# Attention and two feed-forward layers on one core: weight splits between GpSimd and VectorE, and the order of the first loads

**Profiler page.** One profiled execution on the slowest core, in us unless ns is written; L12 is line 12 of the kernel. 1 busy time (PEld: TensorE's weight loads), 2 busy tenths in 40 slices (PEclk: granted clock), 3 DMA queues, 4 the chain that ended last, 5 costly groups with the idle time before them and its releaser, 6 DMA issues.

```text
span 509.0 us, 11657 instructions
## 1 busy us (share of the span) xinstructions
PE 492.9 (97%) x4073; PEld 435.2 (86%) x4073; DVE 356.7 (70%) x1046; ACT 215.2 (42%) x578; POOL 216.8 (43%) x300
## 2 busy tenths in 40 slices
PE   5899999989999999999999999999999999999995
PEld 4677777979898999989999899998899998999993
DVE  3899999766643688745888448885478864588842
ACT  4989999636533322224222342223422233322222
POOL 5889998513322233325333243333433332433333
PEclk9999999999999999999999999999999999999999
DMA  8788998165000300021000210002010002100021
GB/s 267 233 267 289 289 300 255 44 230 224 3 0 1 124 1 1 1 63 62 0 0 0 62 62 0 0 0 62 0 62 0 0 6 56 62 2 1 1 63 65
DMA packets 22285, 40.18 MB, mean 79 GB/s; under 512 B 3024, under 2 KB 4432, under 8 KB 22240
## 3 DMA queue, kind: packets, MB, share of 16 engines
q1 hardware_dynamic: 21728, 39.51, 24.1%
q0 software_dynamic: 512, 0.08, 0.1%
HBM read 30.85 MB, written 8.74 MB: 78 GB/s over the span
## 4 chain that ended last, share of the span: by engine, by line
PE 90%; POOL 3%; DVE 2%; SPq 2%; DMA 1%; issue 1%; ACT 0%; DVEq 0%
PE bank L1086 13%; PE bank L1088 13%; PE bank L1191 13%; PE bank L1192 13%; PE bank L1190 13%; PE bank L1087 13%; PE both L1145 4%; PE bank L1119 4%; PE bank L1107 3%; POOL probs L452 2%; DMA bias_after<-in_base 1%; DVE wout_l L737 1%; SPq L311 0%; SPq L309 0%; POOL bias_late L445 0%
## 5 line engine op out<-in xcount | busy, mean ns | idle before, releaser
L498 POOL TENSOR_TENSOR g_hl<-g_tmp,g_hl 128x384 fp32r<-128x384 f32 x96 | 119.7, 1247 | 268.6 <-ACT g_hl L640 254.4
L634 ACT ACTIVATE g_tmp<-g_tmp 128x384 f32<-128x384 f32 x96 | 50.4, 524 | 211.3 <-DVE g_tmp L903 211.3
L1086 PE MATMUL bank<-xt_h,win_h 128*128 128x384 f32 x384 | 130.1, 339 | 0.3 <-DVE win_l L737 0.3
L1088 PE MATMUL bank<-xt_h,win_l 128*128 128x384 f32 x384 | 129.5, 337 | 0.0
L1087 PE MATMUL bank<-xt_l,win_h 128*128 128x384 f32 x384 | 129.0, 336 | 0.0
L1190 PE MATMUL bank<-wout_h,g_hl 128*128 128x512 f32 x288 | 112.7, 391 | 1.6 <-DVE xt_all L784 1.6
L1192 PE MATMUL bank<-wout_h,g_hl 128*128 128x512 f32 x288 | 113.7, 395 | 0.0
L1191 PE MATMUL bank<-wout_l,g_hl 128*128 128x512 f32 x288 | 113.5, 394 | 0.0
L903 DVE TENSOR_SCALAR g_tmp<-bank 128x384 f32<-128x384 f32 x96 | 52.9, 551 | 69.1 <-PE bank L1088 64.9
L814 DVE CUSTOM_DVE_ANT_0 both<-x_rows_sb,gates 128x512 f32<-128x512 f32 x90 | 96.6, 1114 | 0.0
L908 DVE TENSOR_TENSOR g_tmp<-bank,g_tmp 128x384 f32<-128x384 f32 x96 | 53.5, 558 | 51.3 <-ACT g_tmp L634 51.2
(11 more groups left out here) (80 smaller groups left out, 500.7 us busy)
## 6 DMA issues: line engine op xcount, KB each, us to landing
shifted_v<-in_v SPq DMA_DIRECT2D x19, 256.0 KB, 3.5
v_sb<-in_v SPq DMA_DIRECT2D x18, 256.0 KB, 4.0
q_sb<-in_q SPq DMA_DIRECT2D x17, 256.0 KB, 4.2
k_sb<-in_k SPq DMA_DIRECT2D x17, 256.0 KB, 5.0
x_rows<-x_rows_sb SPq DMA_DIRECT2D x5, 769.5 KB, 5.7
out<-x_rows_sb SPq DMA_DIRECT2D x5, 768.0 KB, 3.6
gates<-in_gs_rows SPq DMA_DIRECT2D x3, 768.0 KB, 12.6
win_raw<-in_w_in SPq DMA_DIRECT2D x8, 256.0 KB, 5.2
```

What stands on the lines that cost most here:

```text
L498: nc.gpsimd.tensor_tensor(g_hl[:, f % 4, 1, :], g_tmp[:, f % 2, :], g_hl[:, f % 4, 0, :].bitcast(F32), ALU.subtract).then_inc(s["g_lo"], 1)
L1086: pe.matmul(dst, ah, bh, start=(i == 0), stop=False)
L1088: last = pe.matmul(dst, al, bh, start=False, stop=end)
```

**Timings so far.**

- median of 3 runs: 513.91 us (511.16 to 514.22)
- profiled execution: 510.72 us, span 509.0 us
- TensorE busy (PE): 492.9 us, 97% of the span
- VectorE, ScalarE, GpSimd busy (DVE, ACT, POOL): 356.7, 215.2, 216.8 us
- chain that ended last, by engine: PE 90%, POOL 3%, DVE 2%, load queue (SPq) 2%, DMA 1%
- GpSimd's subtraction in a dense step (L498), mean: 1247 ns

**Task.**

```python
# attention: 4 batches, 8 heads, 576 rows, head size 64, window 128
scores = scale * np.matmul(q, k.transpose(0, 1, 3, 2))
scores = np.where(mask, scores + slopes[h] * (-abs(rel)), -1e9)   # slopes[h] = 2.0 ** -(h + 1)
attn = softmax(scores)
x = (attn @ v)                        # as 2304 rows of 512
# dense layer: 512 -> 2048 -> 512
h = x @ w_in
g = np.where(h >= 1, h, np.where(h <= -1, 0.0, (h + 1) ** 2 / 4))
x = g @ w_out
# experts: rows with x @ w_skip > 0 go through one of 8 experts, the others pass
out = x.copy()
out[do_compute] = xc + gate_w * (relu(xc @ w1[e]) @ w2[e])
```

**Patch.** Blocks 4 to 9 of the weights get their lower part on GpSimd, between its subtractions of the dense steps; VectorE keeps blocks 10 and 11. In the last woven step VectorE copies the mixed rows before its maximum, and ScalarE rounds block 10 before its own copy of that step. TensorE waits for all copies of mixed rows (`xt_copied`) behind the second-layer products of steps 0 and 1 instead of ahead of them.

At the begin, two blocks of zeros stand ahead of the keys, so that tile 0 has one matmul of 192 columns where it had three of 64. The keys of tiles 0 and 1 are loaded from ScalarE's queue. Only the first head of each bias table is loaded; the others are made from it by doubling (1, 2, 4 heads), for the first table by ScalarE (heads 1 to 3) and GpSimd (4 to 7). Of the constants, the identity comes first and the rest behind tile 5.

```diff
-    base = np.empty((P, KINDS, 2, KW), np.float32)
+    base = np.empty((P, KINDS, KW), np.float32)
...
-        k_sb, _, place = at("k_sb", [P, N // HQ, KD, HQ], F32, A_KEEP)
+        k_sb, _, place = at("k_sb", [P, BLOCKS + N // HQ, KD, HQ], F32, A_KEEP)
...
+        DOUBLES = (1, 2, 4)
+        BIAS_AFTER = {2 + len(DOUBLES) * i + n: (SEAM + i, n) for i in range(2) for n in range(len(DOUBLES))}
+        BIAS_AT = {0: -2, 1: 1, SEAM: 4, SEAM + 1: 7}
...
+        POOL_BLOCKS = WOVEN[BEGUN - 1][0]
...
         # sync
-            load_scored(0, 0, PAIRS, "qk_first")
-            sp.dma_start(bias_start[:, 0, 0:2, :], base_d[:, 0, :, :]).then_inc(s["base_first"], 16)
-            load_scored(0, PAIRS, KD, "qk_in0")
-            load_tile(1)
-            sp.dma_start(bias_late[:, 0, 0:2, :], base_d[:, 2, :, :]).then_inc(s["base_rest"], 16)
-            sp.dma_start(cst[:, :], cst_d).then_inc(s["cst_in"], 16)
+            load_queries(sp, 0, 0, PAIRS, "qk_first")
+            sp.dma_start(bias_start[:, 0, 0, :], base_d[:, 0, :]).then_inc(s["base_first"], 16)
+            load_queries(sp, 0, PAIRS, KD, "qk_in0")
+            sp.dma_start(bias_late[:, 0, 0, :], base_d[:, 2, :]).then_inc(s["base_rest"], 16)
+            load_queries(sp, 1, 0, KD, "qk_in1")
+            sp.dma_start(cst[:, 0:P], cst_d[:, 0:P]).then_inc(s["cst_in"], 16)
...
-            sp.dma_start(bias_late[:, 1, 0:2, :], base_d[:, 3, :, :]).then_inc(s["base_seam"], 16)
-            sp.dma_start(bias_after[:, 0, 0:2, :], base_d[:, 1, :, :]).then_inc(s["base_seam"], 16)
+            sp.dma_start(bias_late[:, 1, 0, :], base_d[:, 3, :]).then_inc(s["base_seam"], 16)
+            sp.dma_start(bias_after[:, 0, 0, :], base_d[:, 1, :]).then_inc(s["base_seam"], 16)
...
             load_tile(5)
+            sp.dma_start(cst[:, P:], cst_d[:, P:]).then_inc(s["cst_rest"], 16)
...
         # gpsimd
-            def slopes(t, lo, hi):
-                for h in range(lo, hi):
-                    nc.gpsimd.tensor_scalar(bias(t, h), bias(t, h % 2), 2.0 ** (h % 2 - h), 1.0, ALU.mult, ALU.mult).then_inc(s["bias_done"], 1)
+            def slopes(t, n):
+                h = DOUBLES[n]
+                if n > 0:
+                    pool.wait_ge(s["bias_done"], BIAS_AT[t] + n)
+                nc.gpsimd.tensor_scalar(bias(t, h, 2 * h), bias(t, 0, h), 2.0 ** -h, 1.0, ALU.mult, ALU.mult).then_inc(s["bias_done"], 1)
...
-            pool.wait_ge(s["base_first"], 16)
-            slopes(0, 2, H)
+            pool.wait_ge(s["bias_act"], 2)
+            nc.gpsimd.tensor_scalar(bias(0, HG, H), bias(0, 0, HG), 2.0 ** -HG, 1.0, ALU.mult, ALU.mult).then_inc(s["bias_done"], 1)
...
             for f in range(NF):
                 g_lower(0, f)
+                for b in WOVEN.get(f, ()):
+                    if b < POOL_BLOCKS:
+                        early_split(b, True)
...
         # scalar
+            load_keys(act, 0, 0, PAIRS, "qk_first")
+            load_keys(act, 0, PAIRS, KD, "qk_in0")
+            load_keys(act, 1, 0, KD, "qk_in1")
+            act.wait_ge(s["base_first"], 16)
+            for n in range(2):
+                h = DOUBLES[n]
+                after(act, s["bias_act"], n)
+                nc.scalar.activation(bias(0, h, 2 * h), bias(0, 0, h), ACT.Copy, scale=2.0 ** -h).then_inc(s["bias_act"], 1)
...
+                if f == BEGUN - 1:
+                    w_upper(WOVEN[f][0])
                 g_upper(0, f)
-                for b in WOVEN[f]:
+                for b in WOVEN[f][f == BEGUN - 1:]:
                     w_upper(b)
...
         # vector
+            nc.vector.memset(k_sb[:, 0:BLOCKS, :, :], 0.0).then_inc(s["no_keys"], 1)
...
             for i in range(NG):
-                if i == 1:
-                    dve.wait_ge(s["cst_in"], 16)
+                if i == 2 * SEAM:
+                    dve.wait_ge(s["cst_rest"], 16)
                     nc.vector.tensor_copy(upper[:, :], cst[:, P:2 * P]).then_inc(s["const_done"], 1)
...
                 if f < T_BACK:
                     turned_out(NG - T_BACK + f)
-                greater(0, f)
+                    greater(0, f)
                 mixed_out(NG - PV_BACK + f)
-                for b in WOVEN[f - 1] if f else ():
-                    w_lower(b)
+            greater(0, BEGUN - 1)
             for b in WOVEN[BEGUN - 1]:
                 w_lower(b)
...
         # tensor
-                            for b, n in ((0, 1), (1, 1), (2, 1)) if t == 0 else ((0, KW // HQ),):
-                                first = max(b0 + b, 0)
-                                end = pe.matmul(dst[:, b:b + n, :], q_sb[row, t, pair, HQ * qh:HQ * qh + HQ], k_sb[row, first:first + n, pair, :],
-                                                start=True, stop=True)
+                            end = pe.matmul(dst, q_sb[row, t, pair, HQ * qh:HQ * qh + HQ], k_sb[row, b:b + KB, pair, :], start=True, stop=True)
...
-            pe.wait_ge(s["xt_copied"], NG)
             pe.wait_ge(s["rest_in"], 32)
             pe.wait_ge(s["const_done"], 1)
             for f in range(BEGUN - LAG):
                 for j in range(TPC):
                     second_product(0, f, j)
+            pe.wait_ge(s["xt_copied"], NG)
             dense(0, None, BEGUN)
```

More of the change, by code:

```diff
@@ L36 @@
 QUADS = 4
+BLOCKS = P // HQ
 SIDE = (0, 1, 1, 0)
@@ L70, in constants @@
         seen = (q >= k) & (q - k < WIN) & (k >= q // S * S)
-        base[:, kind, 0] = np.where(seen, -4.0 * (q - k), MASKED)
-        base[:, kind, 1] = base[:, kind, 0] / 2.0
+        base[:, kind] = np.where(seen, -4.0 * (q - k), MASKED)
     thr = np.broadcast_to(CAP * np.arange(NCAP), (E, NCAP))
@@ L187, in probs_of, with bias @@
             return probs[:, g % PZ, h // 2, :, h % 2, :]
-        def bias(t, h):
+        def bias(t, lo, hi):
             kind = kind_of(t)
-            return bias_late[:, kind % 2, h, :] if kind > 1 else (bias_start, bias_after)[kind][:, 0, h, :]
+            return bias_late[:, kind % 2, lo:hi, :] if kind > 1 else (bias_start, bias_after)[kind][:, 0, lo:hi, :]
         PIECE = 2048
@@ L245, in build @@
         RANKS = TURNED[1][:, 0:(TPC + 1) * E]
-        names = """eps_set first_upper dve_passed pool_passed cst_in rest_in const_done empties
+        names = """no_keys bias_act cst_rest eps_set first_upper dve_passed pool_passed cst_in rest_in const_done empties
             qk_in0 qk_in1 qk_in2 qk_in3 qk_in4 qk_in5 qk_in6 qk_in7 qk_first v_in0 v_in1 v_in2 v_in3 u_in0 u_in1 u_in2 u_in3 base_first base_rest base_seam bias_done
@@ L271, in weights @@
             return [w[i][:, :, :] for w in (wout_raw, wout_h, wout_l)]
-        BLOCKS = P // HQ
         def stage(i, lag):
             return i - lag if 0 <= i - lag < NG else None
-        BIAS_AFTER = {2: (SEAM, 2, 4), 3: (SEAM, 4, 6), 4: (SEAM, 6, 8), 5: (SEAM + 1, 2, 4), 6: (SEAM + 1, 4, 6), 7: (SEAM + 1, 6, 8)}
-        BIAS_AT = {0: 0, 1: H - 2, SEAM: 2 * (H - 2), SEAM + 1: 3 * (H - 2)}
+        DOUBLES = (1, 2, 4)
+        BIAS_AFTER = {2 + len(DOUBLES) * i + n: (SEAM + i, n) for i in range(2) for n in range(len(DOUBLES))}
+        BIAS_AT = {0: -2, 1: 1, SEAM: 4, SEAM + 1: 7}
         SPLITS = [(0, "in"), (0, "out"), (1, "in"), (1, "out"), (2, "in"), (2, "out"), (3, "in"), (3, "out")]
@@ L302, in some_computed, with load_queries, load_keys @@
             return eng.value_load(any_i[0:1, 0:1], min_val=0, max_val=P * (TPC + 1))
+        def load_queries(eng, t, lo, hi, sem):
+            eng.dma_start(q_sb[:, t, lo:hi, :], q_d[:, t, lo:hi, :]).then_inc(s[sem], 16)
+        def load_keys(eng, t, lo, hi, sem):
+            b = BLOCKS * t
+            eng.dma_start(k_sb[:, BLOCKS + b:2 * BLOCKS + b, lo:hi, :], k_d[:, b:b + BLOCKS, lo:hi, :]).then_inc(s[sem], 16)
         @block.sync
         def _(sp):
[L307 to L311, removed]
             def load_tile(t):
-                load_scored(t, 0, KD, f"qk_in{t % QK}")
+                load_queries(sp, t, 0, KD, f"qk_in{t % QK}")
+                load_keys(sp, t, 0, KD, f"qk_in{t % QK}")
             def load_values(t):
@@ L452, in scale @@
                     nc.gpsimd.tensor_scalar(p, p, rden[:, g % PZ, h:h + 1], 1.0, ALU.mult, ALU.mult).then_inc(s["scaled"], 1)
-            pool.wait_ge(s["base_first"], 16)
-            slopes(0, 2, H)
+            pool.wait_ge(s["bias_act"], 2)
+            nc.gpsimd.tensor_scalar(bias(0, HG, H), bias(0, 0, HG), 2.0 ** -HG, 1.0, ALU.mult, ALU.mult).then_inc(s["bias_done"], 1)
             pool.wait_ge(s["base_rest"], 16)
-            slopes(1, 2, H)
+            for n in range(len(DOUBLES)):
+                slopes(1, n)
             def early_split(b, lower):
@@ L461, in early_split @@
                 if lower:
-                    pool.wait_ge(s["w_hi_early"], b + 1)
+                    if b < EARLY_BLOCKS:
+                        pool.wait_ge(s["w_hi_early"], b + 1)
+                    else:
+                        pool.wait_ge(s["w_hi"], b + 1 - EARLY_BLOCKS)
```

(23 more changed lines are left out.)

**Effect.** Change in run time: -0.53%.

| | before | changed |
|---|---|---|
| median, 20 runs each | 511.99 us | 509.69 us |
| lowest and highest | 510.12 to 517.88 us | 505.94 to 513.91 us |
| profiled execution | 510.72 us, span 509.0 us | 510.83 us, span 509.1 us |
| ratio | | 0.9947, interval 0.9931 to 0.9963 |

The change saves 0.53%, 2.7 us of 512 us, with an interval of 1.9 to 3.5 us. The ratio is that of the fast executions, and the medians over all twenty lie 2.3 us apart. A second timing of both gave 509.64 us and a ratio of 0.9944.

The account below looks back on a forecast made before the run. TensorE, nearly gapless between and behind the two touched stretches, was taken to pass savings to the end: 513.9 - 2.3 (begin) - 1.6 (woven passage) = 510.0 us; likeliest 509.8 us, range 507.0 to 512.3.

Parts of the forecast that it names:

- the begin: First 33 us, until TensorE sets the pace: earlier last bias table and less GpSimd work, taken as 2.3 us gained.
- the sum behind them: Whole kernel: 513.9 us less 2.3 and 1.6 us gives 510.0 us; likeliest 509.8 us.
- the woven passage: Change from attention to dense layer near 105 us: TensorE's 1.6 us wait for the last mixed-row copy all goes.
- the rival: Dense steps: GpSimd's subtractions and VectorE's evictions slow each other, twice 1.28 us a block, about 519 us; slower given 0.04.
- The head start: Start of the kernel: the first shift starts about 2 us earlier, the last bias table lands 1.5 to 2 us earlier.

**Why the prediction held, and which step of it did not.**

**The time and its range held, the sum behind them did not.** 509.8 us were forecast in 507.0 to 512.3 us, and 509.69 us were measured. But the forecast started from a median of 513.91 us over 3 runs, and 20 runs put the kernel before at 511.99 us. A gain of 4.1 us was forecast (2.3 at the begin, 1.6 in the woven passage, and 0.2 by which the likeliest time lay below their sum), 2.7 us (1.9 to 3.5) were measured. That the time came out within 0.1 us is luck: the start was 1.9 us too high, and the gain was too large by about as much.

**The woven passage: right.** The prediction said that VectorE's subtractions for the lower halves of the weights hold up the last copy of the mixed rows, that TensorE waits 1.6 us for it, and that GpSimd has room for six of them. The passage from the first dense product to the first second-layer product fell from 16.15 to 14.51 us, and in every one of the eight profiled executions with this part it is 14.49 to 14.52 us; in the three without it, 16.14 to 16.15 us. GpSimd's subtraction still took 1.29 us a block, so the rival, that the two engines slow each other by a factor of two, did not come. The part's moves were not tried apart. Its trace gives an estimate: the last copy, which ended 1.6 us behind TensorE's last mix before (106.68 against 105.09 us), still ended 0.6 us behind it (108.53 against 107.97 us), so about 1.0 of the 1.6 us would come from the moved work and the copy's place on VectorE, and the rest from TensorE's later wait, which hides it.

**A term that was missed: the end.** With the woven part the span ends 3.2 to 3.3 us behind the start of VectorE's last instruction, without it 4.3 to 4.4 us, in all eleven profiles. SyncE's queue waits for TensorE's sequencer there, 0.9 instead of 1.9 to 2.0 us. It goes with the woven part and not with the begin's; what in TensorE's program does it was not tried.

**The begin: the step that failed.** The prediction said that 2.3 us gained before the 33rd microsecond reach the end, because TensorE runs almost without gaps behind it. The begin's part alone measured 512.67 us, a ratio of 1.0017 (0.9994 to 1.0040): no gain. Three things stand in its place.

- The head start was smaller than forecast. VectorE's first addition of the bias (`shift`) started at 5.84 instead of 6.68 us, 0.84 us and not 2 us earlier, and the second group's scores later than before (7.16 against 6.72 us): the second key load on ScalarE's queue held up the queries. With that one load put back on SyncE's queue, the second scores started at 5.66 us.
- The rest of the constants, moved behind tile 5, made a new wait: VectorE stood for 0.7 to 1.8 us near 24 us, and TensorE's mix behind it for 0.7 to 1.8 us, in the three profiles that have the begin's part as it is. (With tile 1's keys on SyncE's queue it was not there.) With the cast that reads them moved later, the wait was gone and the kernel took 507.20 us (ratio 0.9905, 0.9867 to 0.9944).
- What was left was given back between the 12th and the last of the 36 steps of attention, in every profile. The transpose in the 12th step started anywhere from 29.8 to 32.9 us, and the one in the last step at 88.7 to 89.4 us in nine of eleven profiles; in the other two, the changed kernel's own, at 91.8 and 93.4 us. The eight profiles with the begin's part need 0.5 to 5.1 us more from the one mark to the other than the kernel before, and about half of that or more lies in TensorE's gaps that wait for nothing shown: 0.8 to 3.8 us with the begin's part, 0.3 to 0.4 us without. After one of 2.05 us the granted clock fell to 0.58, and the next step of turn, mix and scores took 3.9 us where 2.29 us is usual.

**Main cause of the measured outcome.** The main cause is that TensorE no longer waits 1.6 us for VectorE's last copy of mixed rows. The woven part, which does this, is the one part that gains alone, with a ratio of 0.9974 (0.9953 to 0.9995), and the begin's part alone measured no gain. In the traces the woven part is worth 1.64 us in the passage and 1.07 us at the end (means 4.32 and 3.26 us), 2.7 us together, as much as the whole change measured (1.9 to 3.5 us). Timed alone it measured less, 1.3 us (0.3 to 2.4), so the two accounts are 0.3 us or more apart, and this is not explained. Nor are the parts shown to add: their ratios multiply to 0.9991 and not to 0.9947, with intervals too wide to say whether they help each other. With the wait for the constants removed, the begin's part does seem to help: 0.9905 (0.9867 to 0.9944) lies below the woven part alone beyond both intervals, though no profile shows an earlier end of attention.

**What stays open.** Why the head start is given back. Leaving out a fifth of the loads took the DMA share from 0.88 to 0.72 (kernel before) and from 0.86 to 0.70 (changed, with the cast moved later) and left the last transpose at 88.7 and 89.3 us, though the kernel before gained 2.0 us by it; moving TensorE's instructions by half a packet left it at 89.4 us. Neither the amount of loads nor the place of the instructions is shown as the cause. The traces do tie the gaps to the arrival of instructions: of the 27 gaps in the eleven profiles, 25 end 2.2 to 2.6 us after the start of a packet of queue 8, the instruction queue that got one packet more when 64 matmuls were added to TensorE's program. The other two end after 2.9 and 3.2 us, and these packets come 3.8 to 7.9 us apart. Why some packets come too late, no run shows.

**What to carry to other kernels.**

Work that stands ahead of a copy on a shared engine, with TensorE waiting behind it, is worth moving to an idle engine; here it took away the wait that the trace had shown, 1.6 us, and the idle engine's time for the work could be read from the same trace (1.28 us a block, and 1.29 us after the move). Time gained at the begin of a pipeline counts only if it is still there at the end of the stage: compare the marks of the first and of the last step, not the first alone. A load that is put further back in a queue can become a wait of its first reader, and a second queue can put a later load ahead of an earlier one. And a profile is one execution: where profiles and medians disagree, as here with the cast of the constants moved later, the profile's marks alone don't settle what a part is worth.

**What the runs showed of the hardware that was not expected.**

- TensorE had gaps in the midst of a group of matmuls that wait for nothing the profile shows, up to 2.05 us. Of the 27 from 24 to 92 us in the eleven profiles, 25 end 2.2 to 2.6 us after the start of a packet of queue 8. The longest follows a packet that came late: in the changed kernel the packets started at 50.0, 55.2, 63.1 and 67.5 us, where the kernel before had 47.3, 52.5, 58.3, 64.1 and 70.0 us, and the gap lies from 63.3 to 65.4 us.
- The Trainium skill, page "Runtime: NRT & Kernel Launch", section "Instruction fetch mechanics", says that each engine's sequencer fetches its instructions by its own DMA queue in blocks of 16 KiB, and that the cost of crossing from one block to the next is mostly hidden. The size agrees (26 packets of queue 8, 16384 bytes each). The times above fit a fetch that is not always hidden; no run here changed the fetch alone, so that the gaps come from it is not shown.
- The same 16 matmuls of the scores took 1.56 us in the first 12 us of the changed kernel and 0.81 to 0.88 us later, at a granted clock that the rows give as 1.00 in both. When this ended differed from kernel to kernel: with tile 1's keys on SyncE's queue 32 of them took 1.53 us at 8.26 us already, and with the cast of the constants moved later and 32 small matmuls ahead of the first scores 16 still took 1.56 us at 14.13 us. What makes them slow at first is not shown.
